# First tile of a fused recurrence and two-layer MLP kernel: state copies on the scalar engine, the reciprocal by head pairs, the next tile's units spread among six up projections, and the weight splits redistributed

**Profiler page.** One profiled execution on the slowest core, in us unless ns is written; L12 is line 12 of the kernel. 1 busy time (PEld: TensorE's weight loads), 2 busy tenths in 40 slices (PEclk: granted clock), 3 DMA queues, 4 the chain that ended last, 5 costly groups with the idle time before them and its releaser, 6 DMA issues.

```text
span 990.3 us, 13385 instructions
## 1 busy us (share of the span) xinstructions
PE 962.7 (97%) x4642; PEld 791.0 (80%) x4642; DVE 411.1 (42%) x828; ACT 485.0 (49%) x815; POOL 288.6 (29%) x232
## 2 busy tenths in 40 slices
PE   6888999999999999999999989999999999999998
PEld 5766888888888888888887867888888888888887
DVE  7846555555555545555332752311312213113111
ACT  2344666766666666667578843323333233323322
POOL 6534431111121221111000454433333333333332
PEclk9997999999999999999999989999999999999999
DMA  7522111111122111111020230000000000000000
GB/s 306 187 75 79 48 49 49 48 48 48 48 68 74 48 48 48 48 48 48 1 96 1 64 96 0 2 0 32 0 32 0 0 32 0 0 32 0 32 1 32
DMA packets 9535, 46.20 MB, mean 47 GB/s; under 512 B 1184, under 2 KB 1312, under 8 KB 6432
## 3 DMA queue, kind: packets, MB, share of 16 engines
q1 hardware_dynamic: 9504, 45.82, 13.0%
HBM read 41.09 MB, written 4.72 MB: 46 GB/s over the span
## 4 chain that ended last, share of the span: by engine, by line
PE 91%; DVE 3%; ACT 2%; POOL 2%; issue 1%; DMA 1%; SPq 0%; DVEq 0%; POOLq 0%; ACTq 0%
PE acc L1054 26%; PE h L1041 13%; PE h L1043 13%; PE h L1042 13%; PE acc L1058 13%; PE y_ps L1023 4%; PE a_ps L995 4%; PE a_ps L999 3%; PE y_ps L1018 2%; POOL w_sb L398 1%; DMA x_sb<-weights 1%; PE y_ps L971 1%; POOL g_sb L406 1%; ACT hidden L534 0%; DVE w_sb L739 0%
## 5 line engine op out<-in xcount | busy, mean ns | idle before, releaser
L1054 PE MATMUL acc<-g_sb,w_sb 128*128 128x512 f32 x1152 | 300.9, 396 | 0.0
L1054 PEld LDWEIGHTS acc<-g_sb,w_sb 128*128 128x128 f32 x1152 | 211.1, 188 | 41.6
L1041 PE MATMUL h<-x_sb,w_sb 128*128 (+1 forms) x576 | 231.1, 401 | 6.5 <-issue 4.2
L1043 PE MATMUL h<-x_sb,w_sb 128*128 (+1 forms) x576 | 226.7, 394 | 0.0
L1042 PE MATMUL h<-x_sb,w_sb 128*128 (+1 forms) x576 | 226.6, 393 | 0.0
L406 POOL TENSOR_TENSOR g_sb<-hidden,g_sb 128x512 fp32r<-128x512 f32 x96 | 123.2, 1285 | 247.0 <-ACT g_sb L508 247.0
L837 DVE SCALAR_TENSOR_TENSOR hidden<-h,hidden 128x512 f32<-128x512 f32 x96 | 66.4, 691 | 297.3 <-ACT hidden L566 281.0
L566 ACT ACTIVATE hidden<-h 128x512 f32<-128x512 f32 x96 | 57.4, 598 | 259.4 <-PE h L1043 259.4
L1058 PE MATMUL acc<-g_sb,w_sb 128*128 128x512 f32 x576 | 162.8, 390 | 0.4
L508 ACT ACTIVATE g_sb<-hidden 128x512 fp32r<-128x512 f32 x192 | 117.8, 626 | 82.9 <-PE acc L1058 47.5
L1041 PEld LDWEIGHTS h<-x_sb,w_sb 128*128 128x128 f32 x576 | 109.9, 191 | 29.2 <-issue 5.5
(11 more groups left out here) (116 smaller groups left out, 928.6 us busy)
## 6 DMA issues: line engine op xcount, KB each, us to landing
ring<-loads SPq DMA_DIRECT2D x22, 1152.0 KB, 5.1
x_sb<-weights SPq DMA_DIRECT2D x16, 384.0 KB, 6.5
ring<-weights SPq DMA_DIRECT2D x16, 384.0 KB, 3.1
out<-x_sb SPq DMA_DIRECT2D x5, 768.0 KB, 3.3
hidden<-loads SPq DMA_DIRECT2D x1, 1152.0 KB, 9.4
x_sb<-loads SPq DMA_DIRECT2D x1, 1152.0 KB, 11.5
out<-ring SPq DMA_DIRECT2D x3, 256.0 KB, 2.0
u_sb<-u_rows SPq DMA_DIRECT2D x1, 192.0 KB, 2.5
```

Of the source, the lines that this page charges most:

```text
L1041: nc.tensor.matmul(h_ps[i][:, :], wt[0], xs[0], start=k == 0, stop=False)
L1043: op = nc.tensor.matmul(h_ps[i][:, :], wt[1], xs[0], start=False, stop=k == KT - 1)
L1054: nc.tensor.matmul(acc[c][:, :], w_sb[:, part, f, DM + c * P:DM + (c + 1) * P], g_sb[:, i, 0, :], start=f == 0 and part == 0, stop=False)
```

**Timings so far.**

- time, median of 3 runs: 990.71 us (989.77 to 992.27)
- the profiled execution's own time: 992.03 us
- its span: 990.3 us
- PE busy: 962.7 us (97%)
- DVE, ACT, POOL busy: 411.1, 485.0, 288.6 us
- reciprocal of the power table, 128x512, on DVE: 3353 ns
- one weight slice's rest on POOL (mean): 1992 ns
- masking of one 128x128 block on DVE (mean): 291 ns
- first matmul of the up projections: at 56.81 us
- first matmul of the down projections: at 99.98 us

**Reference program.**

```python
for t in range(S):
    kt, vt, rt = (k[:, :, t], v[:, :, t], r[:, :, t])
    cur = np.einsum('bhd,bhe->bhde', u[None] * kt, vt)
    y[:, :, t] = np.einsum('bhd,bhde->bhe', rt, state + cur)
    state = w[None, :, :, None] * state + np.einsum('bhd,bhe->bhde', kt, vt)

h = x @ w_in                                   # first MLP
sp = np.where(h > 20.0, h, np.log1p(np.exp(np.minimum(h, 20.0))))
x = (h * np.tanh(sp)) @ w_out

h = np.maximum(x @ w_in, 0.0)                  # second MLP
out = h * h @ w_out
```

**Change tried.** In tile 0 the states are copied by ACT (they start at zero, so nothing is decayed) and no longer updated by DVE; the key-value product of tile 0 goes to the banks of the hidden accumulators. The reciprocal and the first batch's hats are made one pair of heads at a time, and the first head sum follows unit 2. PE takes the first two units of tile 1 further ahead, and the fifth and sixth up projection stand among the units of tile 1. ACT rounds x of tile 1's first batch before the arctangents, and its weight roundings stand between the gates. Two weight slices instead of four have their rest taken by DVE; POOL takes the others later, and the reloads of the staging slots are reordered. In the last tile of the first MLP two slices of x2 are made in the first pass and one in the second, each ahead of the gating.

```diff
 W2STAGE = 2 * LCOLS // WCOLS
-W1_DVE = 4
+W1_DVE = 2
 W1_EARLY = 9
...
             kv0 = CHUNK + 2 * HD * (u % 2)
-            return [first[:, 0:CHUNK], second[:, 0:CHUNK]], first[:, kv0:kv0 + 2 * HD], y
+            kv = first[:, kv0:kv0 + 2 * HD]
+            if isinstance(j, int) and j == 0:
+                kv = h_ps[u % 2][:, 0:2 * HD]
+            return [first[:, 0:CHUNK], second[:, 0:CHUNK]], kv, y
...
                 load_w(weights1, w1_stage, w1_in, f)
-            for f in range(W1STAGE, W1STAGE + W1_DVE):
-                reload_w1(f)
             load(1, 0)
-            reload_w1(W1STAGE + W1_DVE)
+            reload_w1(W1STAGE)
             load(1, 1)
-            for f in range(W1STAGE + W1_DVE + 1, FT):
+            for f in range(W1STAGE + 1, W1STAGE + 5):
                 reload_w1(f)
             load(1, 2)
+            for f in range(W1STAGE + 5, FT - 1):
+                reload_w1(f)
             load(1, 3)
+            reload_w1(FT - 1)
             with sp.Fori(2, TILES) as j:
...
             batch(0, 2)
-            for b, slices in enumerate((range(4, 6), range(6, 7), range(7, W1_EARLY)), 1):
+            for b in range(1, BATCH):
                 batch_end(0, b)
-                for f in slices:
-                    split_weights(w1_stage, w1_in, f)
                 if b < BATCH - 1:
...
             batch_end(1, 0)
-            for b in (1, 2):
-                batch(1, b)
-                batch_end(1, b)
+            for f in range(W1_DVE, 4):
+                split_weights(w1_stage, w1_in, f)
+            batch(1, 1)
+            batch_end(1, 1)
+            for f in range(4, W1_EARLY - 1):
+                split_weights(w1_stage, w1_in, f)
+            batch(1, 2)
+            batch_end(1, 2)
+            split_weights(w1_stage, w1_in, W1_EARLY - 1)
             mlp1_tile(0)
...
+            def first_state(u):
+
+                b, p = divmod(u, PAIRS)
+                kv = banks(0, u)[1]
+                act.wait_ge(unit, u + 1)
+                for i in range(2):
+                    rows, cols = slice(HPAD * i, HPAD * i + HD), slice(HD * i, HD * (i + 1))
+                    nc.scalar.activation(st_sb[rows, b, p, cols], kv[rows, cols], ACT.Copy).then_inc(state, 1)
+
             def round_x(j, b):
...
-            def mlp1_group(j, i, passed=None, late=None):
+            def mlp1_group(j, i, passed=None, when=1, slices=()):
...
                     gate(j, f)
-                    if passed and m == 1:
+                    if passed and m == when:
                         round_x(*passed)
+                    if m < len(slices):
+                        for n in slices[m]:
+                            split_weights(w1_stage, w1_in, n)
                 nc.scalar.preload_act_table_set("trig_and_small")
...
                     arc(j, f)
-                if late:
-                    round_x(*late)
                 for f in group:
...
                                  ACT.Copy).then_inc(turned, 1)
-            for b, slices in enumerate((range(0, 5), range(5, 8), range(8, 11), range(11, 12))):
-                for f in slices:
-                    split_weights(w1_stage, w1_in, f)
-                round_x(0, b)
-            for f in range(12, FT):
-                split_weights(w1_stage, w1_in, f)
+            act.wait_ge(consts, 8)
+            early = {4: 0, 6: 1, 9: 2, 11: 3, 13: 4}
+            for u in range(UNITS):
+                b, p = divmod(u, PAIRS)
+                first_state(u)
+                if u in early:
+                    split_weights(w1_stage, w1_in, early[u])
+                if p == 1 and b:
+                    round_x(0, b - 1)
+            round_x(0, BATCH - 1)
             act.sem_inc(acc_free, KT)
-            mlp1_group(0, 0, late=(1, 0))
+            mlp1_group(0, 0, (1, 0), GROUP - 1, ((5,), (6,), (7,)))
+            split_weights(w1_stage, w1_in, 8)
...
                 for i in range(GROUPS - 1):
-                    mlp1_group(j, i + 1, batch_at(j, i)[1])
+                    slices = (((9,), (10,), (11,), (12,)), ((13,), (14,), (15,)), ())[i] if is_start(j) else ()
+                    mlp1_group(j, i + 1, batch_at(j, i)[1], slices=slices)
                 if last_tile(j):
...
-            with act.Fori(0, TILES - 2) as j:
+            mlp1_tile(0)
+            with act.Fori(1, TILES - 2) as j:
                 mlp1_tile(j)
...
-            dve.wait_ge(powers, 3 + PAIRS)
-            nc.vector.reciprocal(pi_sb[:, :, :], pw_sb[:, :, 1:CHUNK + 1]).then_inc(powers, 1)
-            dve.wait_ge(powers, 4 + PAIRS)
+            def inverse_powers(p):
+                dve.wait_ge(powers, 3 + PAIRS)
+                nc.vector.reciprocal(pi_sb[:, p, :], pw_sb[:, p, 1:CHUNK + 1]).then_inc(powers, 1)
+                dve.wait_ge(powers, 4 + PAIRS + p)
+
+            def first_hats(p):
+
+                cols = slice(p * CHUNK, (p + 1) * CHUNK)
+                wait_loaded(dve, 0, 0)
+                rt = loaded(0, 0)[:, RT0:RT0 + PAIRS * CHUNK][:, cols]
+                kt = loaded(0, 0)[:, KT0:KT0 + PAIRS * CHUNK][:, cols]
+                nc.vector.tensor_tensor(rt, rt, pw_sb[:, p, 0:CHUNK], ALU.mult)
+                nc.vector.tensor_tensor(kt, kt, pi_sb[:, p, :], ALU.mult).then_inc(hats, 1)
...
-            make_hats(0, 0)
+            for p in range(2):
+                inverse_powers(p)
+                first_hats(p)
             dve.wait_ge(consts, 8)
-            diag_sum(0, 0)
             for u in range(UNITS):
...
                 mask_scores(0, u)
-                update_state(0, u)
+                if u < 2:
+                    inverse_powers(u + 2)
+                    first_hats(u + 2)
+                if u == 2:
+                    diag_sum(0, 0)
                 if p == 0 and b > 0:
                     take_y(0, b - 1)
+                if u == 1:
+                    make_hats(0, 1)
+                    continue
                 prepare_batch(0, u)
-                if 0 <= u - 6 < W1_DVE:
-                    split_weights(w1_stage, w1_in, u - 6)
+                if u in (8, 10):
+                    split_weights(w1_stage, w1_in, (u - 8) // 2)
                 if p == 1 and b > 0:
                     rest_x(0, b - 1)
+            mask_scores(1, 0)
             take_y(0, BATCH - 1)
             rest_x(0, BATCH - 1)
-            for u in range(AHEAD):
+            dve.wait_ge(state, 2 * UNITS)
+            for u in range(1, AHEAD):
                 mask_scores(1, u)
-                if u:
-                    update_state(1, u - 1)
+                update_state(1, u - 1)
                 if u == PAIRS:
...
                     prepare_batch(1, u)
+                if u == AHEAD - 2:
+                    for f in range(GROUP):
+                        gated(0, f)
+            for f in range(GROUP):
+                rest_g(0, f)
             update_state(1, AHEAD - 1)
...
             make_hats(1, 2)
-            for f in range(GROUP):
-                gated(0, f)
-            for f in range(GROUP):
-                rest_g(0, f)
...
                             update_state(*units[1])
+                    for k in range(2 * i, min(2 * i + 2, KT)) if last_tile(j) else ():
+                        round_x2(TILES, k, 0)
+                        rest_x2(TILES, k, 0)
                     if last_tile(j) and i:
...
                             rest_g(tile, f)
-                    if last_tile(j) and i < KT:
-                        round_x2(TILES, i, 0)
-                        rest_x2(TILES, i, 0)
...
                 vn = loaded(j, b)[:, VN0 + 2 * p * HD:VN0 + 2 * (p + 1) * HD]
-                if p == 0:
-                    pe.wait_ge(hats, BATCH * j + b + 1)
+                if isinstance(n, int) and n < PAIRS:
+                    pe.wait_ge(hats, n + 1)
+                elif p == 0:
+                    pe.wait_ge(hats, BATCH * j + b + PAIRS)
                 if isinstance(n, int) and n < 2:
...
                 if p == 0 and not tile0:
-                    pe.wait_ge(x_rest, BATCH * j + b)
+                    pe.wait_ge(x_rest, BATCH * j + b - (1 if isinstance(j, int) and j == 1 and b == 0 else 0))
                 if not tile0:
...
             for u in range(UNITS):
-                if u < UNITS - 1:
-                    unit_first(0, u + 1)
+                unit_first(*((0, u + 1) if u < UNITS - 1 else (1, 0)))
                 unit_last(0, u)
...
             transposes(0, BATCH - 1)
-            unit_first(1, 0)
+            unit_last(1, 0)
+            unit_first(1, 1)
+
+            def first_up(f):
+                if f < W1_DVE:
+                    pe.wait_ge(w_rest, f + 1)
+                else:
+                    pe.wait_ge(w_rest_pool, f - W1_DVE + 1)
+                up_step(MLP1, 0, f)
             pe.wait_ge(x_rest, BATCH)
-            for f in range(GROUP):
-                pe.wait_ge(w_rest, f + 1)
-                up_step(MLP1, 0, f)
-                unit_last(1, f)
-                unit_first(1, f + 1)
```

(23 more changed lines are left out.)

**After the run.** The kernel needs nearly the same time, 0.38% less.

| | before | after |
|---|---|---|
| time, median | 990.71 us (7 runs) | 986.78 us (7 runs, 986.53 to 988.16) |
| ratio, 95% interval | | 0.9962 (0.9952 to 0.9972) |
| the profiled execution's own time | 992.03 us | 988.16 us |
| its span | 990.3 us | 986.4 us |

The kernel became 3.9 us faster: inside the range of 974 to 987 us, but a third of the 11.2 us forecast. The profiled execution after is the slowest of its seven runs, 1.4 us above their median.

A forecast was written before the change was run, and what follows sets the result against it. TensorE, busy 97% of the span, was taken as the bound, so only its gaps and slow stretches could pay, nearly all before 100 us. 5 - 4 + 10 + 0.5 = 11.5 us less gave 979.5 us, range 974 to 987.

The forecast's parts named there:

- 5 us won in tile 0: First tile: states moved to the scalar engine and two weight splits to GpSimd shorten TensorE's waits for masked scores; 5 us saved.
- 4 us lost at its start by the late head sum: First tile: the later first head sum delays GpSimd's second batch, its key product and a mask; TensorE loses about 4 us.
- About 10 us in the middle: After four up projections: less idle time, less slow clock and a shorter wait ahead of the seventh projection; about 10 us saved.
- 3 us of idle time: After four up projections: x rounded before the arctangents cuts TensorE's idling, 3.9 of 10 us; 3 us saved.
- 5 us of slow clock: Over 80 to 90 us the granted clock was 0.50; two projections filling the units save 5 us.
- 2 to 3 us of the wait ahead of the seventh projection: TensorE's wait before the seventh up projection shrinks; 2 to 3 us saved.
- Slower, 996 us: Strongest way to a slower kernel: late GpSimd weight splits delay projections, clock falls again, no middle gain; slower: chance 0.04.
- 0 to 2 us at the end of the first MLP: Last tile: third x2 slice ready earlier, the 4.19 us gap moves behind two projections; 0 to 2 us saved, taken as 0.5.

**Why the prediction was wrong.**

The main cause of the measured 3.9 us, by the profiles before and after (3.9 us apart too), lies in tile 0. Its last transposes began at 52.31 instead of 54.74 us, 2.4 us sooner, and with the states alone put back on the vector engine they began at 54.48 us. So the state copies on the scalar engine are worth 2.2 us. The other 1.7 us came between there and the first down projection (the middle), which began at 95.88 instead of 99.98 us. From there to the end nothing more was won or lost: the end of the first MLP, from the rests of its last group to the first down projection behind the gap, took 14.76 us before and 14.81 after.

Point by point:

- "5 us won in tile 0, 4 us lost at its start by the late head sum": the sum of +1 was too low, at 2.4 us. The mechanism was right: the late head sum made GpSimd wait 5.70 us and TensorE 1.84 and 1.24 us. But with the head sum put back early, tile 0 ended only 1.5 us sooner, because the hats then came later and TensorE waited 2.0 us for them. So the loss was 1.5 us, not 4, and the gain, by an estimate from these two numbers, 3.9 us, not 5.

- "About 10 us in the middle, as 3 us of idle time, 5 us of slow clock and 2 to 3 us of the wait ahead of the seventh projection": this step failed. The middle gave 1.7 us. From 70 to 100 us TensorE's waits fell from 5.9 to 4.9 us: the one for y (1.6 us) went, the one for the rest of x stayed (2.1 before, 1.8 after), that for a gate ahead of the seventh projection stayed (1.7 and 1.8), and one of 1.1 us for a mask came. The clock was at 0.50 for 13.7 us before and for 13.7 us after.

  The forecast added up three losses of TensorE as if each of them could be won, and as if TensorE would go on setting the pace. In the kernel before it did. The gating of the first four hidden slices stood on the vector engine behind the last unit of the batch and a whole batch's hats, so the idle time and the slow clock of the units delayed it:

```profile
87.05 0.56 DVE L800 SCALAR_TENSOR_TENSOR st_sb<-st_sb,pw_sb,a_ps 48x48 f32<-48x48 f32 x2 [0.72 <-PE y_ps L1023]
...
89.95 0.68 DVE L820 SCALAR_TENSOR_TENSOR hidden<-hidden 128x512 f32<-128x512 f32 x1
```

  The change took the gating ahead of that unit, and there something else held it, a head sum that waited for GpSimd:

```profile
82.02 0.55 DVE L796 TENSOR_REDUCE du_sb<-dq_sb 128x8 f32<-128x384 f32 x1 [3.59 <-POOL dq_sb L432]
82.48 2.49 DVE L855 SCALAR_TENSOR_TENSOR hidden<-hidden 128x512 f32<-128x512 f32 x4
```

  From the end of the fourth projection to the seventh now runs a chain over the scalar engine (gate, table load, arctangents, sines), the vector engine (gating), the scalar engine again (rounding), the vector engine (rests) and the scalar engine's next gate, which frees the accumulator. This stretch took 24 us before and 18 us after, and the seventh projection began 7.0 us sooner (88.01 instead of 95.03 us). No run puts the gating alone back, so its share in these 7.0 us is read from the timelines and not shown.

  That the wait for the rest of x and the slow clock behind it were no longer worth anything is shown: eight matmuls that serve nothing, put into the wait of 1.82 us, shortened the first slow stretch from 6.8 to 3.4 us, and the time was 980.04 us against 979.92 us without them (both kernels with two squares moved ahead of four weight casts at the end of the first MLP). But a longer wait there does cost: with the rounding of x put back behind the arctangents it grew to 5.3 us, and the rests of the last group of the first MLP began 2.5 us later than in the mean of four profiles without that edit.

  Behind the seventh projection TensorE sets the pace again, and there the second slow stretch, from 86.8 to 93.6 us, took back part of the 7.0 us. The way from the seventh projection to the first down projection took 7.87 us instead of 4.95 before. In a second profile of the same program, in which the clock did not fall again, it took 5.29 us. So 2.6 us of the 2.9 are the clock; the rest goes with three transposes that now stand behind the seventh projection instead of ahead of it.

- "Slower, 996 us, if weight slices split late on GpSimd, and the batches behind them, hold up the next projections and the clock falls again" (4 us lost early and 7 us later, less the 5 us won, since 990.7 and 11 would be 1002): a small part of it happened. No wait of TensorE for a weight slice of the first MLP appears. But four slices kept GpSimd busy until 77.6 us, the load of the next batch landed about 1 us later, and the products behind them were what the head sum, and with it the gating, waited for. The clock fell again as well. With the head sum put behind the gating the time was 1.1 us less (978.79 against 979.92 us, in ranges that overlap, both kernels with the two squares moved), since the gating then ran beside GpSimd's products and took 5.18 us instead of 2.49.

- "0 to 2 us at the end of the first MLP, taken as 0.5, since the gap moves behind two projections and the squares make TensorE wait": right in mechanism and nearly in size (0.1 us lost, 0.6 in a second profile). What held the squares is shown by moving them: with two squares of the second MLP ahead of the vector engine's four weight casts the end of the first MLP took 7.49 us instead of 14.81, and the kernel 979.92 us. So behind the earlier slice of x2 four casts in front of the first square kept the gap shut, and that is a good 7 us. Whether moving the squares would have been enough in the kernel before, without the earlier slice, was not run. With all four squares ahead of the casts the stretch took 7.52 us, but a wait of 4.33 us appeared some 16 us later, behind GpSimd's late rests, and the time was 986.36 us.

Open: how much of the middle's gain belongs to which edit. In the four profiles of the same program down projections begin at 95.88, 95.28, 94.51 and 92.48 us, the last without a second fall of the clock, so the middle gave between 1.7 and 5.1 us, and at the rests of the last group these profiles still differ by 2.2 us. In none of them did it give the 10 us of the forecast.

**What to carry to other kernels.**

Before idle time and slow clock of the busiest engine are added up as gains, follow the chain that ends in the next instruction they are meant to bring forward: if it runs over other engines, the sum of that engine's losses is not to be had. Draw this chain for the changed kernel too: a reordering can take the busiest engine out of it, and with it the worth of that engine's idle time and slow clock. An input made ready earlier helps only as far as the next wait; look at what stands in front of the next producer in its engine's own order, and move the one or two operations that are urgent, not all of them. And where two engines meet for shared data paths in a race, split a run into stretches, and take more than one profile of the unedited kernel, before an edit is credited with its whole difference.

**What the runs showed of the hardware.**

In the last pass of the first MLP the vector engine makes four casts of 128x768 while GpSimd takes the rests of the same slices. In the changed kernel, and in the one before, the casts took 0.55 us as long as GpSimd was idle and about 2.16 us beside it. In four profiles of kernels edited only before 90 us, all four casts took 0.56 us and it was GpSimd's first rest that was long. The timelines of the changed kernel:

```profile
580.78 2.15 DVE L781 CAST w_sb<-ring 128x768 fp32r<-128x768 f32 x1
```

and of the kernel with the gating ahead of the head sum:

```profile
574.91 1.96 DVE L781 CAST w_sb<-ring 128x768 fp32r<-128x768 f32 x4
...
575.61 2.95 POOL L402 TENSOR_TENSOR w_sb<-ring,w_sb 128x768 fp32r<-128x768 f32 x1 [8.24 <-DVE w_sb L781]
```

GpSimd's next rests took 1.84 us each. In both kernels GpSimd's first rest starts 0.70 us behind the first cast; in one it gets in ahead of the third cast, in the other it waits until all four are done. With the casts in one piece TensorE waited 1.6 us for the first square instead of 4.8 and its clock stayed at 1.00, and the way from the last group's rests to the next down projection took 9.3 us instead of 14.8. The Trainium skill, page "SBUF — State Buffer", section "SBUF: two separate sides", says that VectorE and GpSimd share one pair of ports as an exclusive lock, held by whichever starts first for its whole instruction; on VectorE's side it names operations in a 2-port mode and, against a GpSimd operation that reads SBUF, those with two SBUF inputs. The traces agree for a single cast (2.15 against 0.55 us) and a single rest (2.95 against 1.84 us). Between casts that follow each other closely the pair went to GpSimd in some profiles and not in others, and here that is worth 5.5 us; what decides it stays open. The kernel with two squares first does not depend on it: its casts took 5.25 us and TensorE did not wait.

The clock fell behind short waits, and not each time. In the changed kernel TensorE idled from 70.4 to 72.24 us and the clock was 0.50 from 73.1 to 79.9 us. It then idled twice, for 1.09 and 1.82 us, and the clock fell again at 86.8 us; with no wait for the mask and one of 1.22 us for the gate, in the other profile of the same program, it did not. With filler matmuls in the first of these waits TensorE idled for only 0.36 us, and the clock fell all the same, at 75.5 us, for 3.4 us.
